# Seven products instead of eight for layer 2's gate and up, over spans of 1024 tokens

### What is the reference?

```python
def _moe_ref(x, w_in, w_out):            # x: 3072 x 512, d_ff 2048
    h = x @ w_in
    ...
    g = np.where(pos, h, np.where(neg, 0.0, (h + beta) ** 2 / (4.0 * beta)))
    return (g @ w_out).astype(np.float32)

def _moe2_ref(x, w1, w2, w3, w_out):     # w1, w2: 512 x 1024
    a = x @ w1
    b = x @ w2
    h = a * b @ w3
    return (h @ w_out).astype(np.float32)
```

### What does the change do?

Gate and up are computed by Winograd's form of Strassen's scheme. A unit is one of the two weights, two blocks of 128 features (i and i + 4) and a span of 1024 tokens; depth, features and tokens are each cut in two, and seven products of half the depth (2 blocks x 3 passes = 6 matmuls each, 42 a unit) stand where eight stood. There are 3 spans of 8 units. GpSimd forms the four sums of x1 blocks for each half of depth of a span, and the four sums of weight blocks for each unit; ScalarE and VectorE split all seven operands of either side. Products that are added are accumulated in one PSUM bank; the other sums are made by ScalarE (copies out of PSUM) and VectorE. The product of gate and up is kept whole for a span (`p_raw`) and split per block of 128 tokens; `down2` then runs for 8 blocks of 128 tokens, 24 matmuls each, after the units of its span. In the last tile of layer 1 the feature blocks are taken in another order (`LAST_ORDER`), which frees slots of `slots_a` for the x1 operands. The tensors of layer 1 and layer 2 share memory, and 896 bytes are left unused ahead of `slots_a`, so that every 512-column matmul operand begins at a multiple of 2048 bytes of a partition.

```diff
+SPANS = TOKENS // (2 * TILE)
+FPAIRS = J2 // 2
+UNITS_PER_SPAN = 2 * FPAIRS
+UNITS = UNITS_PER_SPAN * SPANS
+A22, A11, A12, S1, S2, S3, S4 = range(7)
+B11, T1, B21, T2, B22, T3, T4 = range(7)
+B12 = 7
+PRODUCTS = {"P1": ("b", A11, B11, True), "P5": ("c", S1, T1, True), "P6": ("b", S2, T2, False),
+            "P2": ("a", A12, B21, True), "P3": ("c", S4, B22, False), "P7": ("b", S3, T3, False),
+            "P4": ("b", A22, T4, False)}
+DOWN_ORDER = [4, 5, 6, 7, 0, 1, 2, 3]
+EARLY_BLOCKS, LATE_BLOCKS = slice(0, FPAIRS - 1), slice(FPAIRS - 1, FPAIRS)
...
+LAST_ORDER = [0, 2, 4, 6, 8, 10, 12, 1, 3, 5, 7, 9, 11, 13, 14, 15]
+XS_IN_LAST_TILE = {j + 1: [(0, j)] for j in range(7)}
+XS_IN_LAST_TILE |= {10: [(1, 0), (1, 1)], 11: [(1, 2), (1, 3)], 12: [(1, 4)], 13: [(1, 5)], 14: [(1, 6)]}
+WEIGHTS_IN_LAST_TILE = 13
+XS_AT = {2: (0, range(0, 4)), 3: (0, range(4, 7)), 6: (1, range(0, 4)), 7: (1, range(4, 7))}
...
+        sb("unused_below", [P, 224])
         slots_a = sb("slots_a", [P, J1, 2, 512], F32R)
         slots_b = sb("slots_b", [P, J1, 2, 512], F32R)
...
+        with ExitStack() as layer1:
+            def sb1(name, shape, dt=F32):
+                return layer1.enter_context(nc.sbuf_tensor(name, shape, dt))
+            x_parts = sb1("x_parts", [P, 2, 2, KD, TILE], F32R)
+            g_parts = sb1("g_parts", [P, 2, 2, TILE], F32R)
+            gate = sb1("gate", [P, 2, TILE])
+            attn_work = sb1("attn_work", [P, 2 * KD * TILE])
+            stage = sb1("stage", [P, NSTAGE, 512])
+            sb1("unused", [P, 1024])
+            qkv = sb1("qkv", [P, 2, 3, D])
+            k_raw = sb1("k_raw", [P, 2, PAIRS, CHUNK])
+        x_raw = sb("x_raw", [P, 8, TILE])
+        p_raw = sb("p_raw", [P, J2, 2 * TILE])
+        p_parts = sb("p_parts", [P, 2, 2, J2, P], F32R)
+        out_sb = sb("out_sb", [P, 4, D])
+        w_raw = sb("w_raw", [P, 2, 8, 2 * P])
...
+        def weight_operands(U):
+            flat = slots_b[:, 4 * (U % 2):4 * (U % 2) + 4, :, :].rearrange("p j x n -> p (j x n)")
+            return flat[:, 0:7 * 4 * P].rearrange("p (o x n) -> p o x n", o=7, x=2)
...
+            def product(U, name):
+                S = U // UNITS_PER_SPAN
+                at, operand, tokens, first = PRODUCTS[name]
+                if name == "P1" and U < 2:
                     pe.wait_ge(g_done, J1 * TILES)
                     pe.wait_ge(y_scaled, CHUNKS * TILES)
-                if not (first and j < 2):
-                    pe.wait_ge(p_done, n - 1)
-                for which, (bank_, done) in enumerate(((h_ps[j % 2], a_done), (attn_ps[j % 2], b_done))):
-                    weights = layer2_slot(which, j)
-                    for kc in range(KD):
-                        for w, x in PASSES:
-                            last = nc.tensor.matmul(bank_[:, 0:TILE], weights[:, w, kc * P:(kc + 1) * P],
-                                                    x_parts[:, T % 2, x, kc, :],
-                                                    start=(kc == 0 and (w, x) == PASSES[0]),
-                                                    stop=(kc == KD - 1 and (w, x) == PASSES[-1]))
-                    last.then_inc(done, 1)
-            def down2(T, j):
-                n = J2 * T + j
-                first = T == 0
-                pe.wait_ge(p_hi, n + 1)
-                if first:
-                    pe.wait_ge(w_split, PIECE_OF["fold", j] + 1)
-                for m in range(CHUNKS):
-                    if j == 0 and not first:
-                        pe.wait_ge((out_by_act, out_by_dve)[m % 2], 2 * T - 2 + m // 2 + 1)
-                    if j == 0 and first:
-                        pe.wait_ge((x1_by_act, x1_by_dve)[m % 2], 2 * TILES - 2 + m // 2 + 1)
+                    pe.wait_ge(x1_by_act, 2 * TILES)
+                    pe.wait_ge(x1_by_dve, 2 * TILES)
+                if name == "P1":
+                    pe.wait_ge(wu_split, 2 * U + 2)
+                    if U >= 2 and U % 2 == 0:
+                        pe.wait_ge(a21_read, U // 2)
+                    if U >= 2 and U % 2 == 1:
+                        pe.wait_ge(p_done, 4 * (U // 2))
+                if name == "P5" and U >= 2:
+                    pe.wait_ge(c12_read, U - 1)
+                if name == "P2" and U >= 2:
+                    pe.wait_ge(c11_read, U - 1)
+                if name == "P6":
+                    pe.wait_ge(p1_read, U + 1)
+                if name == "P3":
+                    pe.wait_ge(p5_read, U + 1)
+                if name == "P7":
+                    pe.wait_ge(u2_read, U + 1)
+                if name == "P4":
+                    pe.wait_ge(c22_read, U + 1)
+                if U % UNITS_PER_SPAN == 0:
+                    pe.wait_ge(xs_split, 14 * S + 7 + tokens + 1)
+                for kk in range(2):
+                    for w, x in PASSES:
+                        last = nc.tensor.matmul(bank_of(U, at)[:, :],
+                                                weight_operands(U)[:, operand, w, kk * P:(kk + 1) * P],
+                                                xs(tokens, kk)[:, x, :],
+                                                start=(first and kk == 0 and (w, x) == PASSES[0]), stop=True,
+                                                skip_group_check=True)
+                last.then_inc(product_done[name], 1)
+            def down2(S, at, late=None):
+                n = J2 * S + at
+                if n == 0 and late is not True:
+                    pe.wait_ge(fold_split, J2)
+                if n >= 2 and late is not True:
+                    pe.wait_ge((out_by_act, out_by_dve)[n % 2], n // 2)
+                blocks = [j for j in range(J2) if j % FPAIRS != FPAIRS - 1]
+                if late is None:
+                    blocks += [FPAIRS - 1, J2 - 1]
+                if late is True:
+                    blocks = [FPAIRS - 1, J2 - 1]
+                for j in blocks:
+                    if j == 0:
+                        pe.wait_ge(p_split, p_count(S, at, False))
+                    if j == FPAIRS - 1:
+                        pe.wait_ge(p_split, p_count(S, at, True))
                     for x, w in PASSES:
-                        if m == 0 and x == LO:
-                            pe.wait_ge(p_split, n + 1)
-                        last = nc.tensor.matmul(acc_ps[m][:, :], g_parts[:, j % 2, x, m * P:(m + 1) * P],
-                                                slots_b[:, j, w, :],
+                        last = nc.tensor.matmul(banks[6 + n % 2][:, :], p_parts[:, n % 2, x, j, :],
+                                                fold_slot(j)[:, w, :],
                                                 start=(j == 0 and (x, w) == PASSES[0]),
                                                 stop=(j == J2 - 1 and (x, w) == PASSES[-1]))
-                    if j == J2 - 1 and m < CHUNKS - 1:
-                        last.then_inc(out_done, 1)
-                last.then_inc(p_used, 1)
-            def layer2_tile(T):
-                for j in range(J2):
-                    gate_up(T, j)
-                    if j >= 1:
-                        down2(T, j - 1)
-                down2(T, J2 - 1)
-            for T in range(TILES):
-                layer2_tile(T)
+                if late is not False:
+                    last.then_inc(down2_done, 1)
+            for S in range(SPANS):
+                for U in range(UNITS_PER_SPAN * S, UNITS_PER_SPAN * (S + 1)):
+                    product(U, "P1")
+                    product(U, "P5")
+                    if U % UNITS_PER_SPAN:
+                        product(U - 1, "P4")
+                    product(U, "P6")
+                    product(U, "P2")
+                    product(U, "P3")
+                    product(U, "P7")
+                down2(S, 0, late=False)
+                product(UNITS_PER_SPAN * (S + 1) - 1, "P4")
+                down2(S, 0, late=True)
+                for at in range(1, J2):
+                    down2(S, at)
 
...
+            def weights_high(U):
+                if U < 2:
+                    act.wait_ge(down_done, J1 * (TILES - 1) + (9, 11)[U])
+                else:
+                    act.wait_ge(product_done["P4"], U - 1)
+                act.wait_ge(w_loaded[U % 2], 32 * (U // 2 + 1))
+                nc.scalar.copy(weight_operands(U)[:, A22:S1, HI, :], w_raw[:, U % 2, 1:4, :]).then_inc(wu_hi, 1)
+                act.wait_ge(w_summed, 4 * (U + 1))
+                nc.scalar.copy(weight_operands(U)[:, S1:S4 + 1, HI, :], w_raw[:, U % 2, 4:8, :]).then_inc(wu_hi, 1)
 
...
+            def read_banks(U):
+                S = U // UNITS_PER_SPAN
+                if U % UNITS_PER_SPAN == 0:
+                    act.wait_ge(xs_split, 14 * (S + 1))
+                act.wait_ge(product_done["P1"], U + 1)
+                if U > 0:
+                    act.wait_ge(c11_read, U)
+                nc.scalar.copy(p1_sb, bank_of(U, "b")[:, :]).then_inc(p1_read, 1)
+                act.wait_ge(product_done["P5"], U + 1)
+                if U > 0:
```

(213 more changed lines are left out.)

212 lines of the change are left out of this document (103 added, 109 removed).

### Where does the old version spend its time?

One profiled execution on the slowest core, in us unless ns is written; L12 is line 12 of the kernel. 1 busy time (PEld: TensorE's weight loads), 2 busy tenths in 40 slices (PEclk: granted clock), 3 DMA queues, 4 the chain that ended last, 5 costly groups with the idle time before them and its releaser, 6 DMA issues.

```text
span 1055.7 us, 13114 instructions
## 1 busy us (share of the span) xinstructions
PE 1043.8 (99%) x5632; PEld 852.3 (81%) x5632; DVE 435.3 (41%) x694; ACT 273.7 (26%) x449; POOL 0.2 (0%) x4
## 2 busy tenths in 40 slices
PE   7999999999999999999999999999999999999998
PEld 5788888888888888888888888888888888888887
DVE  5557665444545444545444665222221222222212
ACT  4334432222222222222222444212121211212111
POOL 0000000000000000000000000000000000000000
PEclk9999999999999999999999999999999999999999
DMA  8854322111211111211111340202001020010101
GB/s 263 249 180 140 120 61 80 41 40 41 80 40 50 53 59 40 81 47 63 48 44 41 90 139 11 80 0 80 1 14 66 1 80 1 31 51 1 41 0 40
DMA packets 73354, 68.29 MB, mean 65 GB/s; under 512 B 3536, under 2 KB 52688, under 8 KB 73296
## 3 DMA queue, kind: packets, MB, share of 16 engines
q1 hardware_dynamic: 68976, 59.07, 18.1%
q10 hardware_dynamic: 4320, 8.39, 2.1%
HBM read 52.76 MB, written 14.68 MB: 64 GB/s over the span
## 4 chain that ended last, share of the span: by engine, by line
PE 96%; DMA 2%; DVE 1%; SPq 0%; ACT 0%; issue 0%
PE h_ps L366 25%; PE acc_ps L384 25%; PE acc_ps L466 12%; PE h_ps L443 12%; PE attn_ps L443 12%; PE h_ps L401 2%; PE attn_ps L317 2%; PE attn_ps L345 2%; PE attn_ps L334 1%; PE attn_ps L341 1%; DMA qkv<-in_w_t 1%; DMA stage<-in_w_in 1%; DMA stage<-in_w_t 1%; DVE slots_b L613 0%; SPq L238 0%; ACT slots_b L497 0%
## 5 line engine op out<-in xcount | busy, mean ns | idle before, releaser
L366 PE MATMUL h_ps<-x_parts,slots_a 128*128 128x512 f32 x1152 | 279.5, 393 | 0.0
L384 PE MATMUL acc_ps<-g_parts,slots_b 128*128 128x512 f32 x1152 | 276.2, 390 | 0.0
L384 PEld LDWEIGHTS acc_ps<-g_parts,slots_b 128*128 128x128 f32 x1152 | 215.8, 188 | 45.5 <-issue 0.5
L366 PEld LDWEIGHTS h_ps<-x_parts,slots_a 128*128 128x128 f32 x1152 | 213.5, 188 | 48.2 <-issue 2.6
L738 DVE TENSOR_TENSOR gate<-gate,attn_ps 128x512 f32<-128x512 f32 x48 | 33.0, 688 | 256.5 <-PE attn_ps L443 256.5
L443 PE MATMUL h_ps<-x_parts,slots_a 128*128 128x512 f32 x576 | 138.3, 389 | 0.0
L443 PE MATMUL attn_ps<-x_parts,slots_a 128*128 128x512 f32 x576 | 138.3, 389 | 0.0
L466 PE MATMUL acc_ps<-slots_b,g_parts 128*128 128x512 f32 x576 | 137.4, 389 | 0.0
L443 PEld LDWEIGHTS h_ps<-x_parts,slots_a 128*128 128x128 f32 x576 | 108.1, 188 | 22.5
L466 PEld LDWEIGHTS acc_ps<-slots_b,g_parts 128*128 128x128 f32 x576 | 108.1, 188 | 22.4
L443 PEld LDWEIGHTS attn_ps<-x_parts,slots_a 128*128 128x128 f32 x576 | 108.1, 188 | 22.5
(11 more groups left out here) (43 smaller groups left out, 399.8 us busy)
## 6 DMA issues: line engine op xcount, KB each, us to landing
qkv<-in_k SPq DMA_DIRECT2D x24, 256.0 KB, 2.7
qkv<-in_v SPq DMA_DIRECT2D x24, 256.0 KB, 3.1
qkv<-in_q_t SPq DMA_DIRECT2D x24, 256.0 KB, 4.0
k_raw<-in_k_t SPq DMA_DIRECT2D x24, 256.0 KB, 4.6
x_scratch<-attn_work ACTq DMA_DIRECT2D x6, 1024.0 KB, 4.4
attn_work<-x_scratch SPq DMA_DIRECT2D x6, 1024.0 KB, 5.7
stage<-in_w_out SPq DMA_DIRECT2D x19, 256.0 KB, 2.9
stage<-in_w_in SPq DMA_DIRECT2D x16, 256.0 KB, 4.9
```

The costliest lines, as they stand in the source:

```text
L366: last = nc.tensor.matmul(h_ps[j % 2][:, 0:TILE], slots_a[:, j, w, kc * P:(kc + 1) * P], x_parts[:, T % 2, x, kc, :], start=(kc == 0 and ( ...
L384: last = nc.tensor.matmul(acc_ps[m][:, 0:TILE], slots_b[:, j, w, m * P:(m + 1) * P], g_parts[:, j % 2, x, :], start=(j == 0 and (w, x) == ...
```

### What were the times without the change?

| What | Value |
|---|---|
| median of 3 runs | 1056.6 us |
| the profiled execution: its own time, its span | 1057.5 us, 1055.7 us |
| TensorE (PE) busy | 1043.8 us, 99%, 5632 matmuls |
| VectorE (DVE), ScalarE (ACT), GpSimd (POOL) busy | 435.3, 273.7, 0.2 us |
| TensorE's part of the chain that ended last | 96% |
| of it `down2` L466, `gate_up` L443 | 12%, 24% |
| granted TensorE clock | 1.00 all through (2.4 GHz) |
| layer 2, 800 to 1000 us: PE, DVE, ACT busy | 200.0, 45.7, 39.4 us |

### What happened to the run time?

Faster: a run takes 2.4% less time than it did.

The changed kernel takes 1030.9 us (median of 4 runs, 1029.75 to 1035.69) against 1056.67 us before (4 runs); the ratio is 0.976, 95% interval 0.973 to 0.979. The profiled execution took 1030.91 us, with a span of 1029.1 us where it was 1055.7.

The account below looks back on a forecast made before the run. Layer 2 was taken to be bound by TensorE, its matmuls following each other without a gap. From 1056.6 us, 32.6 us of matmuls went and 10.5 us of waits were added: 1034.5 us, range 1022 to 1044 us.

Parts of the forecast that it names:

- the new waits: Layer 2: TensorE waits that come back with the change, 9.5 us plus 1 us from GpSimd, 10.5 us in all.
- 144 matmuls fewer at an unchanged pace: Layer 2, gate and up: 1008 matmuls replace 1152, pace stays at 226.7 ns, 32.6 us saved, all on the path.
- The start addresses: Matmul operands: their new, aligned starts were priced at nothing, though they could quicken every matmul, in layer 1 too.
- The wait for the last copy of x1 ahead of layer 2: Start of layer 2: it waits 1 us for the last copies of x1.
- The waits at the three span ends: Down product waits for sum and product C12 and the first split, behind the weight-split backlog: 7 us over three spans.
- the backlog of the weight split: Span ends: VectorE's queued weight split brings the down product's wait to 1 to 3.4 us.
- The wait of a unit's last product, P4: Odd units of the first span: the C22 sum comes some 0.5 us late behind queued splits, 1.5 us.
- GpSimd holding VectorE up: Layer 2: GpSimd now and then delays VectorE, adding 1 us.
- The feared way out, sums of 3 us on GpSimd: Layer 2 units: 12 us instead of 9.52, 60 us more, kernel ends at 1094 us; chance of slower 0.06.

### Why was the prediction right, and where its waits were too large?

The forecast was 1034.5 us, the time is 1030.9 us; the direction and the mechanism held, and one group of terms, the new waits, was too large. Part of the rest is luck: in the two profiled executions the start of the kernel, which is the same code, was 1.4 us quicker with the change (the same group of twelve matmuls begins at 48.18 us instead of 49.61).

- **144 matmuls fewer at an unchanged pace, 32.6 us.** This is the main cause of the outcome, and it held: layer 2 went from 391.8 to 365.5 us. Seven products of 6 matmuls for eight take the matmul count from 5632 to 5488, and in the traces before and after, a 128x512 matmul starts every 226.7 ns with TensorE 98 to 99% busy. With one of the seven products computed twice, which puts the 144 matmuls back and leaves all else of the change in place, the kernel took 1061.8 us, 30.9 us more than with the change and 5 us more than before it. On balance nothing else in the change saves time.
- **The start addresses bring nothing.** The forecast priced them at zero. With the 896 unused bytes taken out again the kernel took 1032.85 us, at the same 226.7 ns in layer 1 and in layer 2, and the 95% interval of its ratio to before, 0.975 to 0.978, covers the changed kernel's 0.976. 1.6 us of its profiled execution lie in a dip of the clock that a kernel with the padding shows too.
- **The waits, put at 10.5 us, were 6.4 us by the view of waits and 7.5 us from start to start.** This is the step that was mis-sized. Its parts, as idle time in the view of waits:
  - The wait for the last copy of x1 ahead of layer 2 was put at 1 us and measured 1.09.
  - The waits at the three span ends were put at 7 us and measured 2.40 + 1.79 + 1.14 = 5.3 us. That the backlog of the weight split lengthens them was right, its size (waits of 1 to 3.4 us) was too large: with VectorE's weight split moved behind the end of the span, they became 1.71, 1.14 and 1.14 us, and the kernel took 1029.0 us. The forecast also had the down product wait for the sum and product of C12, the last unit's second quarter. It does, but only because they stand ahead of the split of p in VectorE's queue: that split reads blocks finished by earlier units, and ScalarE's half of it starts 1.6 us before the sum.
  - The wait of a unit's last product, P4, for VectorE's sum of its fourth quarter, C22, in the odd units of the first span was put at 1.5 us and was zero. It was a near miss, as the timeline of the changed kernel around one such unit shows:

```profile
697.14 0.68 DVE L931 TENSOR_TENSOR p_raw<-acc_ps,x_raw 128x512 f32<-128x512 f32 x1
697.26 2.89 PE L546 MATMUL h_ps<-slots_a,slots_b 128*128 128x512 f32 x12
697.86 0.69 DVE L934 TENSOR_TENSOR p_raw<-p_raw,x_raw 128x512 f32<-128x512 f32 x1
698.47 0.68 DVE L958 TENSOR_TENSOR slots_b<-out_sb,slots_b 128x512 fp32r<-128x512 f32 x1
699.07 0.68 DVE L942 TENSOR_TENSOR p_raw<-attn_ps,x_raw 128x512 f32<-128x512 f32 x1
699.98 1.53 PE L546 MATMUL attn_ps<-slots_a,slots_b 128*128 128x512 f32 x6
```

  The C22 sum (L942) ends at 699.75 us, 0.23 us before P4 (the six matmuls at 699.98) begins, where the forecast had it 0.5 us late. The forecast had added up durations of 0.69 us; operations that don't wait for each other start 0.60 to 0.61 us apart (697.86, 698.47, 699.07). From the start of the weight split at 693.37 us to the end of the C22 sum it is 6.38 us, and the eight durations add up to 6.71, so this overlap makes 0.3 of the 0.7 us. The forecast doesn't say from what moment it counted, so where the other 0.4 us went wrong stays open. The same overlap shortens the queue at the span ends.
  - GpSimd holding VectorE up was put at 1 us and cost the path nothing. With the weight sums left out, VectorE's splits of 768 and 1024 columns went from 1013 and 1266 ns to 959 and 1226 ns, and the kernel took 1031.2 us. VectorE is only 53% busy, and during the three waits at the span ends GpSimd has no work. It came near once: in the unit above the two weight splits took 2.52 us beside a GpSimd sum, 2.17 us at 731.46 us without one, and the C22 sum was 0.23 us ahead of P4 instead of the 0.58 us of the odd units before and after it.
- **The feared way out, sums of 3 us on GpSimd, did not come.** A 128x256 sum took 740 to 866 ns on average there, 2.1 times VectorE's 418 ns at most, so that a unit's four sums (3.2 us) take a third of the 9.52 us that TensorE needs for the unit. The Trainium skill, "GPSIMD Engine Reference", section 3.1, has a float32 tensor_tensor of 2048 elements 1.96 times slower on GpSimd than on VectorE; by that rule, an estimate, 418 ns would be some 820 ns, and the trace agrees.

The balance of the spans: the 144 matmuls take 32.6 us off the 1055.7, the new waits put 7.5 us on from start to start (1.25 ahead of layer 2, 5.8 at the span ends, 0.45 in the first matmuls behind them), and the quicker start of this execution takes 1.4 us off. That makes 1029.2 us, against 1029.1 in the trace.

### What carries over to other kernels?

Where one engine is the bound and the others are half idle, a scheme that trades its work for sums on the others pays for each operation saved, at the pace read from the starts of successive groups. The work handed to the others shows up only where the stream of independent work ends, here at the end of each span of tokens: put what the next stage needs first in the queue of the engine that feeds it, and let work for later (the next weights, moved here for 1.3 us of waits) stand behind. Ask of each operation ahead of it whether it is needed or only queued first; here the sums in front of the first split are only queued first, though no run has moved it ahead of them. When such queues are added up from durations, the starts of neighbouring rows are the better measure, as durations overlap; and an idle time counted from the modelled end of a matmul is a little shorter than what the wait costs (2.40 against 2.55 us).

### What did the runs show of the hardware?

- **A short wait was followed by a lower clock, in some executions.** TensorE idled 2.40 us at the same place in the changed kernel, in that without the padding and in that without the weight sums. In the profiles of the last two the granted clock then averaged 0.88 and 0.86 over 10 us, which is 1.00 with a stretch at 1.2 GHz in it, and 18 matmuls took 5.78 and 5.79 us instead of 4.19: 1.6 us lost behind a wait of 2.40. The profile of the changed kernel has the same wait and no dip, so the wait doesn't decide it alone. Over all executions, the mean clock was below 1 in 8 of 12 of these three kernels (1.000 to 0.997), and in 1 of 8 of the two whose longest wait in layer 2 was 1.7 us. Where the dip lies in executions without a profile isn't known; that shorter waits prevent it is likely from these counts, not shown. The kernel before, with no wait in layer 2, has one such mean (0.998) in 7 executions. Nor do the times of whole executions show it plainly: without the weight sums 1030.0 us came with 0.998 and 1030.2 us with 1.000. In the two profiles it makes a wait dearer than its length, and may be why the kernel with the weight split moved gained 1.9 us in the median where its waits shrank by 1.3.
- **GpSimd slows VectorE's operations that read SBUF twice, not those that read PSUM, and the mean hides by how much.** The split of x1 (L865, two SBUF inputs) averaged 838 ns in layer 2, where such a 128x512 operation took 685 before. No single split took 838: 24 of the 28 took 677 to 694 ns, and the 4 that fell beside GpSimd's sums of x1 took 1778 or 1779. Two of them are the first two of the four in the timeline below; the last two lines give the least, the middle and the longest duration (ns) of L865 and of an operation with one input in PSUM (L952), in layer 2.

```profile
754.15 1.48 POOL L1022 TENSOR_TENSOR x_raw<-x_raw 128x512 f32<-128x512 f32 x1
754.40 4.69 DVE L865 TENSOR_TENSOR slots_a<-x_raw,slots_a 128x512 fp32r<-128x512 f32 x4
755.59 1.74 POOL L1024 TENSOR_TENSOR x_raw<-x_raw 128x512 f32<-128x512 f32 x1
...
L865 DVE TENSOR_TENSOR slots_a<-x_raw,slots_a x28: 677/680/1779, 754.4 to 901.8; 128x512 fp32r<-128x512 f32 x28
L952 DVE TENSOR_TENSOR p_raw<-attn_ps,x_raw x12: 692/692/692, 682.5 to 986.5; 128x512 f32<-128x512 f32 x12
```

  The 19 operations with an input in PSUM that ran beside a GpSimd instruction in layer 2 took 674 to 692 ns, as the others did. That GpSimd is the cause is shown where its sums were taken out: the product C22 (L945, two SBUF inputs) took up to 989 ns beside weight sums, and 691 to 693 in all 12 cases without them. The Trainium skill, "SBUF — State Buffer", section "SBUF: two separate sides", says that a VectorE operation with two SBUF inputs and a GpSimd operation that reads SBUF take the shared port pair exclusively, one blocking the other for a whole instruction. The trace agrees on which operations suffer, and on the size: the 1.1 us that a blocked split of x1 loses is of the order of one GpSimd sum of x1 (1.3 to 1.9 us, of which part had passed). The 40 and 54 ns of the weight splits are small because 36 of the 46 ran with GpSimd idle; the slowest took 1717 ns, 0.5 us more than the 1226 of its shape. It goes the other way round too: a 128x256 sum that began inside a weight split at 788.21 us took 1.73 us instead of 0.74, and the split kept its 1226 ns.
